# Unread transposes on TensorE beside the first head, on the way to the experts and between two expert layers

### Which function is being tuned?

```python
def _attn_ref(q, k, v):                       # q, k, v: 4 x 8 x 1152 x 64, f32
    q_pool = q.reshape(B, H, S // 2, 2, D).mean(axis=3)
    scores = (1.0 / np.sqrt(D)) * np.matmul(q_pool, k.transpose(0, 1, 3, 2))
    attn = softmax(scores)                    # in the last axis
    return np.matmul(attn, v)

def _moe_ref(x, w_skip, w_gate, w1, w2):      # x: 2304 x 512, 8 experts, 1024 wide
    do_compute = x @ w_skip > 0               # the other rows pass unchanged
    e_idx, gate_w = argmax and largest softmax term of x @ w_gate
    y = gate_w * (np.maximum(x @ w1[e_idx], 0.0) @ w2[e_idx])
    return where(do_compute, x + y, x)

def _moe2_ref(x, w_gate, w_output_gate, w1, w2):
    e_idx, gate_w = argmax and largest softmax term of x @ w_gate
    eom = sigmoid(x @ w_output_gate)[e_idx]
    return gate_w * eom * (np.maximum(x @ w1[e_idx], 0.0) @ w2[e_idx])

# reference: attention, heads put side by side as rows x, then _moe_ref, then _moe2_ref
```

### What was edited?

`keep_busy(n, bank)` transposes the identity n times into a part of PSUM that nobody reads in that form (bank `OB`, or bank `TR`). Calls are put into the rounds h = -2, -1 and 0 of the attention, behind the product of the counts of the first layer, behind each step of the first layer's last tile, and before the first rows of the second layer are transposed. Two waits are added to TensorE's order: for the scatters of the attention's rows, and for the second layer's first rows.

```diff
+            def keep_busy(n, bank=OB):
+                for _ in range(n):
+                    transpose(PS[:, bank, 0:PN], ident[:, :])
...
                     if after and t < 7:
                         prior(h + 1, next(blocks))
+                    if after and t < 7 and h <= 0:
+                        keep_busy(1)
...
                     if after and t < 7:
                         prior(h + 1, next(blocks))
+                    if after and t < 7 and h <= 0:
+                        keep_busy(2 if h < 0 else 1)
                     if t == 0:
                         if has(h + 2):
                             trans_k(h + 2, 0)
+                            if h == FIRST:
+                                keep_busy(14)
...
                     if t == 1 and has(h + 2):
                         trans_k(h + 2, 1)
+                        if h == FIRST:
+                            keep_busy(5)
...
                     if t == 3 and has(h + 2):
+                        if h == FIRST:
+                            keep_busy(5)
                         trans_qh(h + 2, 1)
+                        if h == FIRST:
+                            keep_busy(4)
...
             pe.wait_ge(ident_set, 1)
             assert NBLK == 15 and KT == 9
+            keep_busy(8)
             for h in range(FIRST, LAST):
...
             nc.tensor.matmul(PS[0:1, 5, 0:NR], onesb[:, 0:1], Raccb[:, :], start=True, stop=True).then_inc(cnt_mm, 1)
+            keep_busy(50, TR)
+            for u in range(2):
+                pe.wait_ge(rt_scat[u], 16 * TB * (B // 2))
+            keep_busy(24, TR)
...
                 if m == 0:
                     trans_x1(start)
+                    keep_busy(4, TR)
                     logits(start)
+                    keep_busy(10, TR)
                     ranks(start)
+                    keep_busy(8, TR)
                     pe.wait_ge(rt_acc, start + (B + 1))
                     nc.tensor.matmul(PS[0:1, LB, 0:NR], onesb[:, 0:1], Raccb[:, :], start=True, stop=True).then_inc(cnt_mm, 1)
+                    keep_busy(20, TR)
+                    pe.wait_ge(x_in[1], 16)
+                    keep_busy(4, TR)
```

### What did one profiled run look like?

How to read it: one execution, slowest core, us unless ns; L and a number is a source line. 1 busy time by engine, 2 the same in 40 slices (tenths; PEclk the granted TensorE clock), 3 DMA queues, 4 the chain that set the end, 5 groups by cost and what they waited for, 6 DMA issues and landing times.

```text
span 1211.0 us, 21762 instructions
## 1 busy us (share of the span) xinstructions
PE 1125.4 (93%) x7630; PEld 918.9 (76%) x7630; DVE 772.4 (64%) x1710; ACT 543.1 (45%) x945; POOL 435.1 (36%) x335
## 2 busy tenths in 40 slices
PE   5999999999999999999964999999949999999996
PEld 3777676776767767667744899999849999999995
DVE  5676777866778666786552776677745565565551
ACT  2555554555545555455442444444424334334420
POOL 0566665677656776567751000000000000000000
PEclk9899999999999999999986999999969999999999
DMA  5162222223222232122237721444865445151100
GB/s 121 50 209 58 69 61 68 70 68 91 71 57 70 72 95 69 50 69 53 57 139 271 269 85 35 166 170 152 292 243 184 167 171 186 35 183 35 35 18 14
DMA packets 74396, 132.57 MB, mean 109 GB/s; under 512 B 11040, under 2 KB 29472, under 8 KB 74320
## 3 DMA queue, kind: packets, MB, share of 16 engines
q10 hardware_dynamic: 26240, 69.22, 15.9%
q1 hardware_dynamic: 43424, 50.58, 15.6%
q0 software_dynamic: 4656, 11.79, 3.0%
HBM read 106.12 MB, written 19.24 MB: 104 GB/s over the span
## 4 chain that ended last, share of the span: by engine, by line
PE 77%; DVE 16%; DMA 3%; issue 1%; POOL 1%; ACT 0%; ACTq 0%; SPq 0%; POOLq 0%; DVEq 0%
PE PS L701 22%; PE PS L568 9%; PE PS L489 7%; DVE mx L992 7%; PE PS L551 6%; PE PS L538 6%; PE PS L714 6%; PE PS L718 6%; PE PS L715 6%; PE PS L552 4%; DVE arena_a L966 3%; DVE KA L975 2%; DVE KA L972 2%; DVE arena_a L985 1%; PE PS L581 1%
## 5 line engine op out<-in xcount | busy, mean ns | idle before, releaser
L441 POOL TENSOR_TENSOR arena_a<-arena_a,arena_p 128x576 f32<-128x576 f32 x224 | 326.2, 1456 | 151.3 <-ACT arena_p L811 136.1
L992 DVE TENSOR_REDUCE mx<-PS 128x1 f32<-128x384 f32 (+1 forms) x480 | 249.0, 551 | 167.0 <-PE PS L538 161.8
L701 PE MATMUL PS<-moe,W 128*128 128x128 f32 x2432 | 283.8, 278 | 1.8 <-ACT moe L894 1.8
L701 PEld LDWEIGHTS PS<-moe,W 128*128 128x128 f32 x2432 | 280.9, 195 | 4.3 <-ACT moe L894 2.6
L811 ACT ACTIVATE arena_p<-PS 128x576 f32<-128x576 f32 x288 | 187.3, 651 | 153.6 <-PE PS L552 148.4
L551 PE MATMUL PS<-QHT,KA 128*128 128x288 f32 x576 | 200.1, 351 | 0.4 <-ACT QLT L822 0.4
L538 PE MATMUL PS<-KA,QHT 128*128 128x384 f32 (+1 forms) x480 | 175.6, 369 | 11.3 <-DVE mx L992 10.3
L1096 DVE TENSOR_TENSOR W2L<-W2R,W2H 128x1024 fp32r<-128x1024 f32 x148 | 175.1, 1245 | 5.0 <-ACT W2H L783 5.0
L552 PE MATMUL PS<-QLT,KB 65*128 65x288 f32 x576 | 171.3, 301 | 0.0
L568 PE MATMUL PS<-arena_p,arena_a 128*64 128x288 f32 x1152 | 164.9, 423 | 1.1 <-issue 1.1
L783 ACT CAST W2H<-W2R 128x1024 fp32r<-128x1024 f32 x148 | 144.3, 1048 | 46.8 <-PE PS L718 41.1
(11 more groups left out here) (171 smaller groups left out, 1147.5 us busy)
## 6 DMA issues: line engine op xcount, KB each, us to landing
W<-in_moe_w ACTq DMA_DIRECT2D x16, 2048.0 KB, 14.7
W2R<-in_moe_w ACTq DMA_DIRECT2D x16, 2048.0 KB, 9.6
moe<-xs SPq DMA_DIRECT2D x40, 258.0 KB, 2.7
arena_a<-in_k SPq DMA_DIRECT2D x32, 288.0 KB, 2.9
arena_a<-in_v SPq DMA_DIRECT2D x32, 288.0 KB, 2.8
KB<-KA SPq DMA_DIRECT2D x32, 288.0 KB, 3.1
arena_a<-in_q SPq DMA_DIRECT2D x32, 256.0 KB, 3.2
xs<-padrow SPq DMA_DIRECT2D x8, 258.0 KB, 3.2
```

Of the source, the lines that this page charges most:

```text
L441: nc.gpsimd.tensor_tensor(Acc[u], Acc[u], P[u][:, t, :], ALU.add).then_inc(acc_step, 1)
L701: last = nc.tensor.matmul(PS[:, HB + f // 4, (f % 4) * PN:(f % 4 + 1) * PN], W1[s][:, d, f * PN:(f + 1) * PN], xT[:, d, :], start=(d == 0) ...
L992: vec.reduce_max(mx3[0:n, t, c:c + 1], PS[0:n, MXB + b % 2, 0:KB_], AX.X).then_inc(pr_max, 1)
```

### How long did it take before?

| what | us |
| --- | --- |
| median of 3 runs | 1212.58 |
| lowest and highest | 1207.18, 1212.7 |
| the profiled execution's own time | 1212.71 |
| its span in the profile | 1211.0 |
| PE busy | 1125.4 (93%) |
| DVE busy | 772.4 (64%) |
| ACT busy | 543.1 (45%) |
| POOL busy | 435.1 (36%) |

### What was expected?

Added TensorE work can gain only through the clock, with TensorE at half pace pacing head 0. Terms: 1212.6 - 5 (opening) - 0 (before the experts) - 0.3 (between the layers) = 1207.3; predicted 1207.5 us, range 1202 to 1213.

### Faster or slower?

Run time went down by 0.68%.

| what | before | after |
| --- | --- | --- |
| median, us | 1212.57 (12 runs) | 1203.97 (12 runs) |
| lowest and highest, us | 1207.0, 1214.03 | 1200.9, 1206.44 |
| span of the profiled execution, us | 1211.0 | 1200.3 |
| PE busy, us | 1125.4 | 1136.9 |
| mean granted clock of the profiled execution | 0.968 | 0.982 |

The ratio of the times is 0.9932, with a 95% interval of 0.9917 to 0.9947: 8.6 us by the medians, a gain of 0.7%. TensorE does 11.5 us more of work, as the trace counts it, and the program is shorter.

A forecast was written before the change was run, and what follows sets the result against it.

The forecast's parts named there:

- The first head is paced by TensorE at the lower level, and by VectorE otherwise: Opening, head 0: at the upper clock DVE would pace it, about 14 to 15 us instead of 19.35, 4.5 us less.
- The stretch before it: Opening, before head 0: loses about 1 us of waits on matmuls.
- the fillers costing 0.5: Opening: the added transposes (28, 21 and 14) mostly fall into waits and cost about 0.5 us.
- Nothing on the way to the experts: Before the experts: first tile's products can run sooner, but work then waits for the next tile's rows; gain 0.
- Almost nothing between the layers, because the clock falls again: Between the layers: after 20 fillers TensorE idles some 6 us and the clock falls again; counted as -0.3 us.
- the 2.3 us named as "to be had": Between the layers: first products take 9.51 us against 7.25 us at 862.63, so 2.3 us could be gained.
- The way to slower: Opening: too few transposes to lift the clock, some 35 times 0.1 us before awaited products, 1216 us; slower by over 0.5%: 0.07.

### Why was the prediction right?

The prediction was 1207.5 us (its own terms add up to 1207.3), 5 us under the time before, nearly all from a faster clock in the opening; measured were 1203.97 against 1212.57 us, 8.6 us less, ratio 0.9932. The range of 1202 to 1213 reached from a gain of 10 us to none, so lying in it proves little, and a gain over 0.5%, which is what came, had been given 0.38 against 0.55 for a change within 0.5%: the gain was undersized. The main cause is the one forecast: the unread transposes beside the first products of rounds -1 and 0 (the round that prepares head 0, and head 0 itself) bring TensorE to the upper clock level before head 0 and keep it there, so that head 0 took 14.68 instead of 19.35 us. The opening's transposes were worth 7.9 us in the comparison that differs in nothing else, with unread products put into the waits of three later heads on both sides (1202.07 against 1209.97 us); those beside the products alone were worth 6.0 us (1203.96 us). The later transposes showed no net gain (0.9991 of the time before, 0.9973 to 1.0009, with them alone).

- **The first head is paced by TensorE at the lower level, and by VectorE otherwise: right.** It was put at 14 to 15 us instead of 19.35, and took 14.68. The granted clock from 35 to 46 us went from 0.54 and 0.53 to 1.00, and VectorE's waits for TensorE within the head from 5.4 to 1.9 us; the end of the head was a chain of TensorE's products before and of VectorE's maxima after. VectorE was busy for 13.0 us of this head before, two thirds of it, and for 12.1 of the 14.68 us after: its work and some waits are what is left, and this is what made the number come out. In two other profiles with the same opening transposes a short stretch at the lower level lay within the head (granted 0.59 from 24 to 28 us) and it took 15.7 us; but it had begun 1.3 us earlier there, and the end of head 1 was the same.
- **The stretch before it: 1 us less, the fillers costing 0.5: undersized.** Head 0 could begin 1.85 us earlier (24.27 against 26.12 us), and head 1, behind it, was 0.6 us shorter too, which was not counted. Together 7.1 us in the two profiles, against 5 forecast. In the four profiles with the old opening the end of head 1 was at 63.4 to 65.3 us (mean 64.2), in the seven with all of the opening's transposes at 56.1 to 57.6 (mean 56.6): 7.6 us. The fillers' own cost can't be seen, since most fell into waits. The last microsecond up to 8.6 is within the spread of the runs and not assigned.
- **Nothing on the way to the experts: right by the times.** The first products ran in 7.41 us instead of 10.10, and the work then waited for the second tile's rows; their load took 6.37 us and ended just as much earlier, 11.5 us, as the stage had begun. With the later transposes alone the time was not measurably changed. What was not seen: the clock can also fall behind the experts' first tile. With the later transposes left out three of seven profiles lost 1.6 to 3.2 us there, with them none lost more than 0.4 us; whether they are the reason is not shown.
- **Almost nothing between the layers, because the clock falls again: right that it falls, wrong on where, and the sign is the other.** It was expected to fall in a wait behind the 20 transposes; it had fallen already in the wait of 3.23 us ahead of them, for they took 4.53 us, 0.23 us each, where 8 just before that wait had taken 1.07 us. The first products there took 9.38 us against 9.51. The profile after even loses 1.0 us in this place: the scatter of the last tile took 7.03 instead of 6.45 us (that the change did this is not shown), and the 4 transposes put behind the arrival of the rows, 1.11 us at the lower level, stand ahead of the real ones, which began 0.95 us after the rows had landed instead of 0.59. Where the gap was filled without a hole, the products took 7.41 us and the kernel was 2 us faster (1199.99 against 1202.04 us, five runs each). So the 2.3 us named as "to be had" were on the path; what failed was a filling with holes of 3.2 and 4.4 us.
- **The three heads in which VectorE also has routing steps were not seen.** In each, TensorE waits 1.16 us for VectorE, and in the profile before the clock falls behind it, which costs 1.6 us a head; in the profile after the waits are there and the falls are not, which makes 4.8 us of the 10.7 us between the two profiles. Filling these waits with unread products made the kernel before 2.5 us faster (ratio 0.9979, 0.9963 to 0.9995) and the change 2 us (1202.04 against 1203.97, on different chips). That the falls are from the wait is shown by this: they are in 12 of 21 such heads over seven profiles without the products and in none of 21 over seven with them. That the change makes them rarer is not: with the waits filled on both sides the difference is still 8.4 us (1210.42 against 1202.04).
- **The way to slower**, too few transposes to lift the clock and each in the way, was seen in the profile after at one place only, the 4 between the layers, and it cost 0.4 us.

The Trainium skill, on the page "TensorE: Matmul & The Clock Gate", section "The HAM clock gate (the "warmup" mystery)", says that the ramp of one and the same kernel varies from run to run. The traces agree as far as they go: in four profiles whose opening is that of the kernel before, head 1 ended between 63.4 and 65.3 us.

### What carries over to other kernels?

Where a stretch has a low granted clock, ask which engine would pace it at full clock; here the gain was the difference to that engine's pace, and nothing where a load ended the wait. Let unread products run into every hole of a wait up to the next real product, and put none behind the event that releases it. And when two profiles differ by more than the edited stage explains, compare the iterations of the unchanged loop one by one before the edit is given the credit.

### What did the hardware show that was not expected?

A wait of TensorE of 1.16 us in a stretch that is otherwise dense was followed by a fall of the granted clock in some executions and not in others: 21.6 against 20.0 us for the head. The three heads with it fell together in the profile before, none fell in the profile after, the last two in that of the kernel with the blocks' transposes alone, and the last one in that with the gap between the layers filled.

An early rise did not last: with 36 transposes in the first 11 us and none later, the granted clock was at 0.98 until 18 us and then at 0.50 until 40 us. Head 0 began 1.9 us earlier than before and took 19.8 us instead of 19.35, and the time was that of before (ratio 0.9999, 0.9982 to 1.0016).

The first rows have to be read with care: the granted clock is given as 1.00 from 4 to 8 us in the profile after, while the timeline has

```profile
4.90 2.97 PE L489 MATMUL PS<-ident 128*128 128x128 f32 x14
```

0.21 us each, which is the pace of the lower level (80 take 8.96 us at the upper). In the two profiles with the later transposes alone and the old opening the row stays at 1.00 for the whole of the first 46 us, though head 0 takes 19.8 us there. Before the first recorded change the duration of like products tells the level, not the record.
